# Inverse norms of q on columns beside those of k, then spread to a row, in a channel attention with two MLPs

### What is the reference?

```python
# q, k, v: (1, 6016, 256); w_in: (256, 2048); w_out: (2048, 256), all float32
qn = q / (norm(q, axis=tokens) + 1e-06)       # one norm per channel
kn = k / (norm(k, axis=tokens) + 1e-06)
s = kn.transpose(0, 2, 1) @ qn / tau          # (256, 256): row = channel of k, column = channel of q
s = s - s.max(-1, keepdims=True)
a = exp(s);  a /= a.sum(-1, keepdims=True) + 1e-09
x = (v @ a)                                   # (6016, 256)
x = square(relu(x @ w_in1)) @ w_out1
y = leaky_relu(x @ w_in2, 0.01) @ w_out2
```

### What was edited?

The sums of squares of q are made as columns, like those of k, by four products of `sq_sum` blocks with two columns of ones. One square root, two additions of epsilon (k's with -tau) and one reciprocal on 128x4 elements give both inverse norms as columns. VectorE multiplies the identity by each column of q's, which makes two 128x128 diagonal blocks; TensorE multiplies ones by them, which gives the row of inverse norms on all partitions, and ScalarE copies that row from PSUM to SBUF. In the order of TensorE the sums keep their place, and the new products stand before the last tile of half 0; ScalarE's copy stands behind its load of the exponential's table. The first half of one weight split of VectorE (`weights_lo_half(0)`) moves from behind `scores(0)` to before it, and GpSimd's first sum waits for the reciprocal.

```diff
--- before.py
+++ after.py
@@ -147,9 +147,9 @@
         warm = at("warm", [P, 2], F32, o_small)
         tau_c = at("tau_c", [P, 1], F32, o_small + 32)
         tau_neg = at("tau_neg", [P, 1], F32, o_small + 64)
-        k_norm = at("k_norm", [P, CB], F32, o_small + 96)
-        k_den = at("k_den", [P, CB], F32, o_small + 128)
-        k_inv = at("k_inv", [P, CB], F32, o_small + 160)
+        norm = at("norm", [P, 2, CB], F32, o_small + 96)
+        den = at("den", [P, 2, CB], F32, o_small + 128)
+        inv = at("inv", [P, 2, CB], F32, o_small + 160)
         s_min = at("s_min", [P, CB], F32, o_small + 192)
         e_sum = at("e_sum", [P, CB], F32, o_small + 224)
         e_den = at("e_den", [P, CB], F32, o_small + 256)
@@ -176,8 +176,7 @@
 
         ones = at("ones", [P, P], F32, o_g)
         ident = at("ident", [P, P], F32, o_g + 512)
-        q_norm = at("q_norm", [P, C], F32, o_g + 1024)
-        q_den = at("q_den", [P, C], F32, o_g + 2048)
+        diag = at("diag", [P, CB, P], F32, o_g + 1024)
         q_inv = at("q_inv", [P, C], F32, o_g + 3072)
         s_neg = at("s_neg", [P, CB, C], F32, o_g + 4096)
         e = at("e", [P, CB, C], F32, o_g + 6144)
@@ -193,8 +192,8 @@
 
         sq = [banks[i].rearrange("p (i c) -> p i c", i=2) for i in range(SQ_BANKS)]
 
-        k_sums = banks[2][:, 0:2 * CB].rearrange("p (b two) -> p b two", two=2)
-        q_sums = banks[3][:, 0:C]
+        sums = banks[2][:, 0:4 * CB].rearrange("p (i b two) -> p i b two", i=2, two=2)
+        q_row = banks[3][:, 0:C]
         eT_banks = [banks[i][:, 0:CB * P] for i in (4, 5)]
 
 
@@ -218,12 +217,14 @@
         tile_hi = sem("tile_hi")
         act_hi = sem("act_hi")
         chunk_split = sem("chunk_split")
-        k_sums_ready = sem("k_sums_ready")
-        q_sums_ready = sem("q_sums_ready")
+        sums_ready = sem("sums_ready")
         gram_ready = sem("gram_ready")
-        k_rooted = sem("k_rooted")
-        q_rooted = sem("q_rooted")
+        rooted = sem("rooted")
         normed = sem("normed")
+        inverted = sem("inverted")
+        diag_made = sem("diag_made")
+        q_row_ready = sem("q_row_ready")
+        q_inv_ready = sem("q_inv_ready")
         scored = sem("scored")
         max_ready = sem("max_ready")
         exp_ready = sem("exp_ready")
@@ -519,7 +520,7 @@
 
             pool.wait_ge(raw_loaded, 32)
 
-            pool.wait_ge(normed, 3)
+            pool.wait_ge(inverted, 1)
             pool.tensor_tensor(raw_row(0, T1), raw_row(0, B12), raw_row(0, B11), ALU.subtract).then_inc(x0_sums[T1], 1)
             pool.wait_ge(x0_sums[T1], 1)
             pool.tensor_tensor(raw_row(0, T2), raw_row(0, B22), raw_row(0, T1), ALU.subtract).then_inc(x0_sums[T2], 1)
@@ -580,19 +581,21 @@
 
 
 
-            for c in TAIL_CHUNKS:
-                wait_chunk(c)
-                for t in range(QK_TILES):
-                    if c == TAIL_CHUNKS[-2] and t == QK_TILES - 1:
-                        pe.wait_ge(constants, 1)
-                        pe.wait_ge(chunk_added, TILES - 1)
-                        pe.matmul(q_sums, ones[:, :], sq_sum[:, 0, 0, :], start=True, stop=True).then_inc(q_sums_ready, 1)
-                        for b in range(CB):
-                            total = pe.matmul(k_sums[:, b, :], sq_sum[:, 0, 1, b * P:(b + 1) * P], ones[:, 0:2],
-                                              start=True, stop=True)
-                        total.then_inc(k_sums_ready, 1)
-                    last = gram_chunk(0, c, t)
-            last.then_inc(gram_ready, 1)
+            def totals():
+                pe.wait_ge(constants, 1)
+                pe.wait_ge(chunk_added, TILES - 1)
+                for i in range(2):
+                    for b in range(CB):
+                        last = pe.matmul(sums[:, i, b, :], sq_sum[:, 0, i, b * P:(b + 1) * P], ones[:, 0:2],
+                                         start=True, stop=True)
+                last.then_inc(sums_ready, 1)
+
+            def spread_q():
+                for b in range(CB):
+                    pe.wait_ge(diag_made, b + 1)
+                    last = pe.matmul(q_row[:, b * P:(b + 1) * P], ones[:, :], diag[:, b, :], start=True, stop=True)
+                last.then_inc(q_row_ready, 1)
+
             def transposes(i):
                 pe.wait_ge(exp_ready, i + 1)
                 pe.wait_ge(constants, 2)
@@ -601,12 +604,22 @@
                                         e[:, i, j * P:(j + 1) * P], ident[:, :])
                 last.then_inc(eT_ready, 1)
 
-            for c in TAIL_CHUNKS:
-                if c == TAIL_CHUNKS[-1]:
-                    transposes(0)
+            def gram_tail(b, c, after=None, then=None):
                 for t in range(QK_TILES):
-                    last = gram_chunk(1, c, t)
-                last.then_inc(gram_ready if c == TAIL_CHUNKS[-1] else chunk_used, 1)
+                    wait_chunk(c)
+                    last = gram_chunk(b, c, t)
+                    if t == after:
+                        then()
+                return last
+
+            middle, late, final = TAIL_CHUNKS
+            gram_tail(0, middle)
+            gram_tail(0, late, 1, totals)
+            gram_tail(0, final, 1, spread_q).then_inc(gram_ready, 1)
+            gram_tail(1, middle).then_inc(chunk_used, 1)
+            gram_tail(1, late).then_inc(chunk_used, 1)
+            transposes(0)
+            gram_tail(1, final).then_inc(gram_ready, 1)
 
 
             def fold_part(f, i, j):
@@ -830,11 +843,11 @@
 
             weights_hi(0)
             weights_hi(1)
-            act.wait_ge(q_sums_ready, 1)
-            act.activation(q_norm[:, :], q_sums, ACT.Sqrt).then_inc(q_rooted, 1)
-            act.wait_ge(k_sums_ready, 1)
-            act.activation(k_norm[:, :], k_sums[:, :, 0], ACT.Sqrt).then_inc(k_rooted, 1)
+            act.wait_ge(sums_ready, 1)
+            act.activation(norm[:, :, :], sums[:, :, :, 0], ACT.Sqrt).then_inc(rooted, 1)
             act.activation(warm[:, 1:2], ones[:, 0:1], ACT.Exp)
+            act.wait_ge(q_row_ready, 1)
+            act.activation(q_inv[:, :], q_row, ACT.Copy).then_inc(q_inv_ready, 1)
             x_high(0, 0)
             weights_hi(2)
             exponentials(0)
@@ -1115,21 +1128,22 @@
             weights_lo(0)
             dve.wait_ge(tau_loaded, 16)
             dve.tensor_scalar(tau_neg[:, :], tau_c[:, :], -1.0, None, ALU.mult).then_inc(normed, 1)
-            dve.wait_ge(q_rooted, 1)
-            dve.tensor_scalar(q_den[:, :], q_norm[:, :], NORM_EPS, None, ALU.add).then_inc(normed, 1)
-            dve.wait_ge(k_rooted, 1)
+            dve.wait_ge(rooted, 1)
+            dve.tensor_scalar(den[:, 0, :], norm[:, 0, :], NORM_EPS, None, ALU.add).then_inc(normed, 1)
             dve.wait_ge(normed, 1)
-            dve.tensor_scalar(k_den[:, :], k_norm[:, :], NORM_EPS, tau_neg[:, 0:1], ALU.add, ALU.mult).then_inc(normed, 1)
-            dve.wait_ge(normed, 2)
-            dve.reciprocal(q_inv[:, :], q_den[:, :]).then_inc(normed, 1)
+            dve.tensor_scalar(den[:, 1, :], norm[:, 1, :], NORM_EPS, tau_neg[:, 0:1], ALU.add, ALU.mult).then_inc(normed, 1)
             dve.wait_ge(normed, 3)
-            dve.reciprocal(k_inv[:, :], k_den[:, :]).then_inc(normed, 1)
+            dve.reciprocal(inv[:, :, :], den[:, :, :]).then_inc(inverted, 1)
+            dve.wait_ge(constants, 2)
+            dve.wait_ge(inverted, 1)
+            for b in range(CB):
+                dve.tensor_scalar(diag[:, b, :], ident[:, :], inv[:, 0, b:b + 1], None, ALU.mult).then_inc(diag_made, 1)
 
 
             def scores(i):
                 dve.wait_ge(gram_ready, i + 1)
-                dve.wait_ge(normed, 5)
-                dve.scalar_tensor_tensor(out=s_neg[:, i, :], in0=gram[i], scalar=k_inv[:, i:i + 1], in1=q_inv[:, :],
+                dve.wait_ge(q_inv_ready, 1)
+                dve.scalar_tensor_tensor(out=s_neg[:, i, :], in0=gram[i], scalar=inv[:, 1, i:i + 1], in1=q_inv[:, :],
                                          op0=ALU.mult, op1=ALU.mult).then_inc(scored, 1)
                 dve.wait_ge(scored, i + 1)
                 dve.tensor_reduce(s_min[:, i:i + 1], s_neg[:, i, :], AX_X, ALU.min).then_inc(max_ready, 1)
@@ -1147,8 +1161,8 @@
                 dve.wait_ge(e_den_ready, i + 1)
                 dve.reciprocal(e_inv[:, i:i + 1], e_den[:, i:i + 1]).then_inc(e_inv_ready, 1)
 
+            weights_lo_half(0)
             scores(0)
-            weights_lo_half(0)
             numerators(0)
             weights_lo_half(1)
             scores(1)
```

### What did one profiled run look like?

One profiled execution on the slowest core, in us unless ns is written; L12 is line 12 of the kernel. 1 busy time (PEld: TensorE's weight loads), 2 busy tenths in 40 slices (PEclk: granted clock), 3 DMA queues, 4 the chain that ended last, 5 costly groups with the idle time before them and its releaser, 6 DMA issues.

```text
span 1019.7 us, 13197 instructions
## 1 busy us (share of the span) xinstructions
PE 1014.8 (100%) x4608; PEld 858.5 (84%) x4608; DVE 724.4 (71%) x1195; ACT 675.8 (66%) x1189; POOL 31.4 (3%) x38
## 2 busy tenths in 40 slices
PE   9999999999999999999999999999999999999998
PEld 8888888888888888888888888888888888888887
DVE  6999766667667666666558677867777777777665
ACT  7898877777777777777666556555555556555454
POOL 5700000000000000000000000000000000000000
PEclk9999999999999999999999999999999999999999
DMA  9800121140130131125361001002002002000001
GB/s 364 315 21 22 33 81 48 51 137 32 67 137 31 68 121 49 68 77 190 114 210 63 1 25 58 1 1 80 1 1 81 1 1 82 1 1 35 6 0 42
DMA packets 33874, 69.27 MB, mean 68 GB/s; under 512 B 2832, under 2 KB 18704, under 8 KB 33808
## 3 DMA queue, kind: packets, MB, share of 16 engines
q1 hardware_dynamic: 33232, 67.25, 18.9%
q10 hardware_dynamic: 576, 1.18, 0.3%
HBM read 44.56 MB, written 23.86 MB: 67 GB/s over the span
## 4 chain that ended last, share of the span: by engine, by line
PE 99%; DMA 0%; ACT 0%; ACTq 0%; issue 0%
PE psum L537 32%; PE psum L539 32%; PE psum L538 32%; PE psum L544 3%; DMA qk<-in_k 0%; PE psum L589 0%; ACT out_buf L1022 0%; PE psum L600 0%; ACTq L740 0%; PE psum L591 0%
## 5 line engine op out<-in xcount | busy, mean ns | idle before, releaser
L885 ACT ACTIVATE g_hi<-g 128x496 fp32r<-128x496 f32 (+1 forms) x384 | 237.7, 619 | 200.1 <-DVE g L1196 76.3
L1186 DVE TENSOR_TENSOR g_lo<-g,g_hi 128x496 fp32r<-128x496 f32 (+1 forms) x384 | 260.2, 678 | 137.7 <-ACT g_hi L885 135.4
L537 PE MATMUL psum<-g_hi,wout_hi 128*128 128x496 f32 (+1 forms) x768 | 295.4, 385 | 0.0
L539 PE MATMUL psum<-g_hi,wout_lo 128*128 128x496 f32 (+1 forms) x768 | 295.4, 385 | 0.0
L538 PE MATMUL psum<-g_lo,wout_hi 128*128 128x496 f32 (+1 forms) x768 | 295.4, 385 | 0.0
L539 PE MATMUL psum<-xop_hi,win_lo 128*128 128x496 f32 (+1 forms) x672 | 258.5, 385 | 0.0
L537 PE MATMUL psum<-xop_hi,win_hi 128*128 128x496 f32 (+1 forms) x672 | 258.4, 385 | 0.0
L538 PE MATMUL psum<-xop_lo,win_hi 128*128 128x496 f32 (+1 forms) x672 | 258.4, 385 | 0.0
L537 PEld LDWEIGHTS psum<-g_hi,wout_hi 128*128 128x128 f32 x768 | 144.2, 188 | 26.6
L538 PEld LDWEIGHTS psum<-g_lo,wout_hi 128*128 128x128 f32 x768 | 144.2, 188 | 26.5
L539 PEld LDWEIGHTS psum<-g_hi,wout_lo 128*128 128x128 f32 x768 | 144.2, 188 | 26.5
(11 more groups left out here) (105 smaller groups left out, 694.4 us busy)
## 6 DMA issues: line engine op xcount, KB each, us to landing
up_parts<-park_up SPq DMA_DIRECT2D x8, 896.0 KB, 4.3
qk<-in_q SPq DMA_DIRECT2D x15, 384.0 KB, 9.4
qk<-in_k SPq DMA_DIRECT2D x13, 384.0 KB, 10.8
stage_o<-in_w_out SPq DMA_DIRECT2D x16, 256.0 KB, 3.4
down_parts<-park_down SPq DMA_DIRECT2D x8, 512.0 KB, 2.9
raw<-in_vT SPq DMA_DIRECT2D x8, 496.0 KB, 4.8
x_tiles<-out_buf SPq DMA_DIRECT2D x8, 496.0 KB, 2.9
raw<-x_tiles SPq DMA_DIRECT2D x8, 496.0 KB, 4.2
```

The source lines that it names most:

```text
L537: pe.matmul(out, a_hi, b_hi, start=start and i == 0, stop=False, **more)
L539: last = pe.matmul(out, a_lo, b_hi, start=False, stop=stop and i == len(operands) - 1, **more)
L885: act.activation(g_hi[:, tile, 0:W], g[:, tile, 0:W], ACT.Copy).then_inc(g_hi_made[tile], 1)
L1186: dve.tensor_tensor(g_lo[:, tile, 0:W], g[:, tile, 0:W], g_hi[:, tile, 0:W].bitcast(F32), ALU.subtract).then_inc(g_split[tile], 1)
```

### What were the times without the change?

| what | value |
|---|---|
| time, median of 3 runs | 1021.45 us (1021.27 to 1021.47) |
| span of the profiled execution | 1019.7 us |
| TensorE (PE) busy | 1014.8 us (100%) |
| VectorE (DVE) busy | 724.4 us (71%) |
| ScalarE (ACT) busy | 675.8 us (66%) |
| GpSimd (POOL) busy | 31.4 us (3%) |
| chain of waits that ended last | 99% PE |

### What happened to the run time?

Change in run time: +0.15%.

| what | before | after |
|---|---|---|
| time, median (runs) | 1021.7 us (19) | 1023.18 us (19) |
| span of the profiled execution | 1019.7 us | 1022.1 us |
| TensorE busy | 1014.8 us | 1016.5 us |
| VectorE busy | 724.4 us | 724.2 us |

The ratio after to before is 1.0015, 95% interval 1.0009 to 1.0021: about 1.5 us slower. One of the 19 times after, 1130.14 us, is of an execution at a granted clock of 0.851 and stands outside the ratio. The other 18 do not scatter evenly: six lie from 1022.04 to 1022.19 us, eight from 1023.12 to 1023.42 us, four from 1023.94 us up. The profiled execution after took 1023.94 us, so it shows a slower kind. The kernel before has two groups too, ten of its 19 times up to 1021.70 us and nine from 1022.15 us up; its profile is of the lower one, and what makes the upper one was not profiled.

The account below looks back on a forecast made before the run. TensorE was taken to bound the kernel. About 0.7 us of added TensorE work, plus 0.1 us for the diagonal blocks, less 0.2 us of ended wait, gave about 0.6 us slower: 1022.0 us, range 1021.2 to 1022.6 us.

Parts of the forecast that it names:

- That TensorE bounds the kernel, and what it loses near 40 us arrives at the end: Behind the attention TensorE runs without a gap, 880.00 of 880.00 us busy, so losses or gains near 40 us arrive unchanged.
- The sums of q and k, put at 1.10 us: On TensorE, q and k as columns are eight column passes, 1.10 us, against 0.87 us for the old sums.
- The spreading products, put at 0.45 to 0.55 us: The two TensorE products that spread the row: 256 columns and four loads, estimated at 0.45 to 0.55 us.
- The diagonal blocks should be ready about when TensorE comes for them, within 0.1 us: VectorE's blocks before TensorE's spreading products: ready about when needed, counted as 0.1 us in the sum.
- That most of the 0.23 us wait before the first transposes would go, worth 0.2 us: TensorE's wait for ScalarE's exponential: the later exponential meets delayed transposes, so most of 0.23 us goes, counted as 0.2 us.
- The sum of 0.6 us and the range up to 1022.6 us: Whole kernel: 0.7 + 0.1 - 0.2, about 0.6 us slower; 1022.0 us predicted, range 1021.2 to 1022.6 us.
- the added work, put at 0.7 us: On TensorE: column sums 1.10 us plus spreading products 0.5 us, less the old sums' 0.87 us, about 0.7 us more.

### Why was the prediction wrong?

The change costs about 1.5 us (ratio 1.0015, interval 1.0009 to 1.0021; medians 1021.7 and 1023.18 us), and the main cause is a collision on the way to the diagonal blocks, on two engines that don't bound the kernel. In the profile after, VectorE's first multiply on the identity, 0.28 us when free, took 1.383 us, until 0.08 us behind the end of GpSimd's 1.27 us sum on v, which the same reciprocal had released, and TensorE stood 1.26 us in its loads before the spreading products. With GpSimd's sum made to wait for both blocks the kernel took 1022.2 us, 0.6 us above the kernel before it. With the identity read from PSUM, at the same clock times and GpSimd still running, the first block took 0.350 us; that profiled execution took 1022.93 us against 1023.94 us, and the median was 1022.45 us.

- **That TensorE bounds the kernel, and what it loses near 40 us arrives at the end.** Right. TensorE is busy in all of the 880.00 us from 120 us on in both profiles. Added products alone, put into the kernel before, made it 0.86 us slower, for 1.00 us of work less a 0.23 us wait that they filled.
- **The sums of q and k, put at 1.10 us.** They took 0.88 us against 0.87 before: the eight passes with two columns take 0.11 us each (0.88 / 8), not the 0.14 us that I took from the four before (0.55 / 4). Over by 0.2 us.
- **The spreading products, put at 0.45 to 0.55 us.** They took 0.44 us. Right, at the lower edge.
- **"The diagonal blocks should be ready about when TensorE comes for them, within 0.1 us."** This is the step that failed. The wait was 1.26 us in the profile after. I had taken VectorE's two multiplies by themselves and had not asked what else the same reciprocal sets off: the diff itself makes GpSimd's sum wait for it, so the sum starts within 0.04 us of the first block (41.17 and 41.13). The reciprocal that the change removed had run beside the same sum without either being held (1.75 and 1.28 us, from 39.97 and 40.64), but the kernel before held a warning elsewhere: its weight split took 1.12 us beside GpSimd's second sum and ended 0.55 us behind it, where it takes 0.67 us undisturbed. For the chain alone the term was nearly right: with GpSimd held back the wait is 0.16 us.
- **That most of the 0.23 us wait before the first transposes would go, worth 0.2 us.** The wait is gone, but it gave back little: from the start of half 1 to the end of the first transposes TensorE took 2.87 us before and 2.82 us with GpSimd's sum held back, since the transposes' own part grew by 0.15 us or so.
- **The sum of 0.6 us and the range up to 1022.6 us.** Without the collision the kernel was 0.6 us slower (1022.2 us), but the sum met that partly by luck: the added work, put at 0.7 us, was under 0.5 us (0.01 for the sums, 0.44 for the spread), the wait for the blocks, put at 0.1 us, was 0.16 us, and the gain, put at 0.2 us, was 0.05 us. The range had no room for the collision.

The time is not one number but three groups. Of 29 undisturbed times of the changed kernel ten lie between 1021.97 and 1022.29 us, nine between 1023.12 and 1023.42 us and ten from 1023.94 us up. The two profiled executions (1023.94 and 1024.07 us) are of the last group: VectorE's last addition of squares was late, TensorE waited 0.92 and 1.04 us before the sums, v was there before the reciprocal was done, and the first block was held. The variant with the identity in PSUM had an addition as late and no held block, so the lateness comes on top and is not shown to be the change's. The lowest group was profiled with only VectorE's scores moved back ahead of the weight split (1022.06 us): the sums on time, blocks of 0.48 us together, and GpSimd's sum, released by the load of v at 40.60 when the second block had just begun, held for 0.1 us (1.37 us). With the spread used later, v landed at 40.70 and the sum held the second block for 1.373 us (1022.95 us); the middle group should be this case, but no execution of it was profiled in the changed kernel. Who goes first is settled within a few hundredths of a us: the block was held where GpSimd's recorded start was 18 or 37 ns behind its own, the sum where it was 40 ns behind.

The Trainium skill, SBUF — State Buffer, Who interferes with whom, says that VectorE and GpSimd share a pair of ports to SBUF, that it is locked for a whole instruction, and that whoever issues first makes the other block fully. The trace agrees that a whole operation is waited out: the held block ended 0.08 us behind GpSimd's 1.27 us sum, and a held sum ended 1.13 us behind VectorE's block (1.37 us in all) and 1.15 us behind VectorE's weight split (1.79 us in all). On who is first the recorded starts don't decide: VectorE's is the earlier one in all four profiles in which a block and the sum meet, held or not. The Trainium skill, VectorE: DVE Perf Modes, Mode 2×_2P, says that the form of such a multiply which takes both ports needs its operands in SBUF; the trace agrees there too, with 0.350 us at most from PSUM beside GpSimd's sum, at a price of about 0.07 us a block when nothing collides (0.346 against 0.28 us).

Later use of the spread doesn't help: with the spreading products behind the second tile of half 1 and the collision left in, the kernel took 1022.95 us, and TensorE waited 1.10 us before the first transposes instead. Removing the blocks does: with TensorE transposing the inverse column, read 128 times over, the kernel took 1021.88 us, ratio 1.0002 (0.9994 to 1.0011) to the kernel before. So no form of the idea that was tried came under the kernel before: VectorE's 1.75 us reciprocal of the row, which it removes, held TensorE by no more than 0.23 us.

### What carries over to other kernels?

When a change puts a VectorE operation on the path, look up what GpSimd does at that time, and above all what the same semaphore releases on both: an engine that is 3% busy can hold another off for one whole operation. Read the view of a line for which instance is the long one, and not only for the two durations: here the start of the last one shows that the first was held. A recorded start within some hundredths of a us of another doesn't tell who goes first, and a load's arrival can turn it; separate groups of times are the sign of it. Where TensorE can make the small thing (here a row from a column, by transposing it read with stride 0), it needs neither engine.

### What did the runs show of the hardware?

- Of two equal VectorE multiplies back to back, both with source and destination in SBUF, the first was held by GpSimd's sum though the sum's recorded start was 0.037 us behind its own: 1.383 us, then 0.273 us. The wait stands inside the operation's recorded time, not as idle time before it, and so counts as VectorE's busy time.
- VectorE's 1.75 us reciprocal (128x256, source and destination in SBUF) ran beside the same GpSimd sum with neither held (1.75 and 1.28 us).
- The weight split of VectorE (two inputs from SBUF, 128x512) took 0.67 to 0.69 us when not held and 1.76 us behind GpSimd's second sum in the profile after, ending 0.54 us behind it. Where the split or a block was first, GpSimd's sum ended 1.13 to 1.15 us behind it.
- The four column products (128x2, float32, two passes each) took 0.88 us, 0.11 us a pass, where the passes with 256 columns of the float32 Gram products take 0.21 us each (2.47 us for 12 loads): with two columns the time no longer follows the columns.
